# Fused attention and MLP block: where k's maxima are broadcast and where the fourth pair of q is turned

**Profile.** How to read it: one execution, slowest core, us unless ns; L and a number is a source line. 1 busy time by engine, 2 the same in 40 slices (tenths; PEclk the granted TensorE clock), 3 DMA queues, 4 the chain that set the end, 5 groups by cost and what they waited for, 6 DMA issues and landing times.

```text
span 1426.4 us, 20578 instructions
## 1 busy us (share of the span) xinstructions
PE 1376.7 (97%) x7545; PEld 1207.4 (85%) x7545; DVE 940.8 (66%) x1497; ACT 678.1 (48%) x1124; POOL 695.8 (49%) x504
## 2 busy tenths in 40 slices
PE   4999999999999999999999999999999999999997
PEld 4898989899998989898888888888888888888886
DVE  7777968787777878663345556745675565755554
ACT  5655555565555556543344334443354333543332
POOL 6583636364463736342484454734565345633320
PEclk9999999999999999999999999999999999999999
DMA  7523131313232232122432311141111511112111
GB/s 189 126 47 98 38 92 35 85 40 86 57 68 75 55 88 53 36 89 64 161 89 69 116 53 60 59 147 60 60 40 50 177 45 45 60 47 102 59 45 59
DMA packets 202558, 107.87 MB, mean 76 GB/s; under 512 B 138560, under 2 KB 179648, under 8 KB 201472
## 3 DMA queue, kind: packets, MB, share of 16 engines
q1 hardware_dynamic: 198464, 106.06, 26.0%
q10 hardware_dynamic: 4032, 0.98, 0.4%
HBM read 88.12 MB, written 18.87 MB: 75 GB/s over the span
## 4 chain that ended last, share of the span: by engine, by line
PE 84%; DVE 7%; POOL 4%; ACT 2%; issue 1%; SPq 1%; ACTq 1%; DMA 0%; DVEq 0%
PE psum L749 16%; PE psum L993 9%; PE psum L995 9%; PE psum L994 9%; PE psum L927 7%; PE psum L930 7%; PE psum L929 7%; PE psum L737 3%; PE psum L739 3%; PE psum L738 3%; PE psum L724 2%; DVE qT_lo L1889 1%; POOL q_full L1630 1%; PE psum L918 1%; PE psum L919 1%
## 5 line engine op out<-in xcount | busy, mean ns | idle before, releaser
L1615 POOL TENSOR_TENSOR w_lo<-w_full,w_hi 128x768 fp32r<-128x768 f32 (+1 forms) x72 | 177.5, 2468 | 160.7 <-ACT w_hi L1175 160.0
L2099 DVE TENSOR_TENSOR r_buf<-psum,r_buf 128x512 f32<-128x512 f32 x260 | 178.8, 689 | 79.6 <-PE psum L995 72.7
L993 PE MATMUL psum<-hid_hi,w_hi 128*128 128x512 f32 x576 | 225.4, 391 | 0.2 <-DVE hid_lo L2071 0.2
L995 PE MATMUL psum<-hid_hi,w_lo 128*128 128x512 f32 x576 | 224.3, 389 | 0.0
L994 PE MATMUL psum<-hid_lo,w_hi 128*128 128x512 f32 x576 | 224.1, 389 | 0.0
L1175 ACT ACTIVATE hid_full<-psum 128x512 f32<-128x512 f32 x128 | 76.9, 601 | 231.7 <-PE psum L930 231.7
L927 PE MATMUL psum<-ub_hi,w_hi 128*128 128x512 f32 x448 | 176.2, 393 | 0.0
L930 PE MATMUL psum<-ub_hi,w_lo 128*128 128x512 f32 x448 | 174.5, 390 | 0.0
L929 PE MATMUL psum<-ub_lo,w_hi 128*128 128x512 f32 x448 | 174.4, 389 | 0.0
L1402 ACT ACTIVATE hid_hi<-hid_full 128x512 fp32r<-128x512 f32 x128 | 79.7, 632 | 145.3 <-DVE hid_full L2089 118.1
L2071 DVE SCALAR_TENSOR_TENSOR hid_lo<-hid_full,hid_hi 128x512 fp32r<-128x512 f32 x128 | 92.6, 724 | 58.3 <-ACT hid_hi L1402 58.2
(11 more groups left out here) (174 smaller groups left out, 3368.3 us busy)
## 6 DMA issues: line engine op xcount, KB each, us to landing
w_full<-in_moe_w_ch SPq DMA_DIRECT2D x40, 512.0 KB, 3.6
w_full<-in_moe_w_ch SPq DMA_DIRECT2D x40, 256.0 KB, 2.7
v_full<-in_v SPq DMA_DIRECT2D x64, 128.0 KB, 2.7
u_scratch<-us SPq DMA_DIRECT2D x32, 256.0 KB, 2.0
r_buf<-u_scratch SPq DMA_DIRECT2D x16, 512.0 KB, 9.1
out_dram<-obuf SPq DMA_DIRECT2D x8, 1024.0 KB, 7.4
k_full<-in_k SPq DMA_DIRECT2D x62, 128.0 KB, 2.7
q_full<-in_q SPq DMA_DIRECT2D x60, 128.0 KB, 2.6
```

The source lines that it names most:

```text
L993: mm(o, w2_hi[:, s, r, wc], hid_hi[:, s, r, ch], start=(fresh and r == 0), stop=False)
L995: last = mm(o, w2_lo[:, s, r, wc], hid_hi[:, s, r, ch], start=False, stop=(full and r == 1))
L1615: return nc.gpsimd.tensor_tensor(o, a, hi.bitcast(F32), ALU.subtract)
L2099: ve.tensor_tensor(r[:, n, ch, :], psum[:, n, :], r[:, n, ch, :], ALU.add).then_inc(e_ready.sem, 1)
```

**Timings so far.**

| | before |
|---|---|
| median of 3 runs | 1427.16 us (1426.01 to 1427.4) |
| profiled execution: own time, span | 1429.15 us, 1426.4 us |
| granted TensorE clock, mean | 0.994 |
| TensorE busy | 1376.7 us (97%) |
| VectorE busy | 940.8 us (66%) |
| GpSimd busy | 695.8 us (49%) |
| ScalarE busy | 678.1 us (48%) |

**Computes.**

```python
# attention with separate softmaxes, per head (8 batches, 8 heads, 576 tokens, 64 features)
q_s = exp(q - max(q, -1));  q_s /= sum(q_s, -1) + 1e-9
k_s = exp(k - max(k, 2));   k_s /= sum(k_s, 2) + 1e-9
kv  = einsum('bhsd,bhse->bhde', k_s, v)
x   = einsum('bhsd,bhde->bhse', q_s, kv)          # then heads side by side: (8, 576, 512)
# gated MLP
u, v = split(gelu(x @ w_in));  v_n = layernorm(v) * g_ln
gated = u * (w_sg @ v_n + b_sg)
y = x + gated @ w_out
# second block: low rank token mixing, then a wide MLP
u2 = y + (y.T @ U @ V).T
out = u2 + relu(u2 @ w_ch1) @ w_ch2
```

**Change tried.**

`kmax_B` moves from behind `y_t(b, 1)` and `qT(n, 1)` into `y_t(b, 1)`, ahead of its last contraction tile. `qT(n, 3)` moves ahead of `kv(n, 3)` and writes slot 2 in place of slot 0; it no longer waits for y_lo 1, and TensorE waits for its qT_lo ahead of `y(b, 3)`, whose banks are those of slot 2. `x(n, 1)` now waits for y_lo 1. The lists of ScalarE, GpSimd and VectorE are reordered around these.

```diff
-QT_SLOT = (1, 1, 1, 0)
+QT_SLOT = (1, 1, 1, 2)
@@ y_t (TensorE)
                 for kk in range(KT):
-                    if kk == 1 and inner is not None:
-                        inner()
+                    if m == 1 and kk == 1 and n is not None:
+                        kmax_T(n, 1)
+                    if m == 1 and kk == 3 and n is not None:
+                        kmax_B(n, 1)
@@ batch (TensorE)
                 y_t(b, 0)
-                y_t(b, 1, None if last else lambda: kmax_T(n, 1))
+                y_t(b, 1, n)
                 if not last:
                     qT(n, 1, (qTl_ready.sem, qTl_ready.done(n, 0)))
-                    kmax_B(n, 1)
...
                 y(b, 2)
                 if not last:
+                    qT(n, 3)
                     kv(n, 3)
-                    qT(n, 3, (yl_ready.sem, yl_ready.done(b, 1)))
                     x(n, 0)
+                    pe.wait_ge(qTl_ready.sem, qTl_ready.done(n, 3))
                 for i in range(3, TT):
                     y(b, i)
                 if not last:
-                    for m in range(1, KT):
-                        x(n, m, (yl_ready.sem, yl_ready.done(b, 2)) if m == 2 else None)
+                    x(n, 1, (yl_ready.sem, yl_ready.done(b, 1)))
+                    x(n, 2, (yl_ready.sem, yl_ready.done(b, 2)))
+                    x(n, 3)
@@ batch (ScalarE)
+                if not last:
+                    k_exp(n, 2)
                 y_t_out(b, 1, first)
                 if not last:
                     qT_h(n, 1)
+                    k_exp(n, 3)
                     q_exp(n, 2)
-                    k_exp(n, 2)
-                    k_exp(n, 3)
...
                 y_h(b, 0)
+                if not last:
+                    qT_h(n, 2)
                 y_h(b, 1)
                 if not last:
-                    qT_h(n, 2)
+                    qT_h(n, 3)
                 y_h(b, 2)
                 if not last:
                     kv_h(n, 3)
-                    qT_h(n, 3)
                     x_h(n, 0)
@@ batch (GpSimd)
+                    k_lo_(n, 2)
                     q_sub(n, 2)
-                    k_lo_(n, 2)
-                    q_mul(n, 2)
                     q_sub(n, 3)
                     k_lo_(n, 3)
+                    q_mul(n, 2)
                     q_mul(n, 3)
@@ batch (VectorE)
                     k_colmax(n, 1)
-                    q_max(n, 2)
...
                     k_sub(n, 2)
                     k_sub(n, 3)
+                    q_max(n, 2)
                     qT_l(n, 1)
+                    q_max(n, 3)
                     q_sum(n, 2)
-                    q_max(n, 3)
                     q_sum(n, 3)
                     kv_inv(n, 2)
                     kv_l(n, 2)
...
                 y_l(b, 0)
+                if not last:
+                    qT_l(n, 2)
+                    kv_inv(n, 3)
+                    qT_l(n, 3)
                 y_l(b, 1)
                 if not last:
-                    qT_l(n, 2)
+                    kv_l(n, 3)
                 y_l(b, 2)
                 if not last:
-                    kv_inv(n, 3)
-                    kv_l(n, 3)
-                    qT_l(n, 3)
                     x_l(n, 0)
```

More of the change, by code:

```diff
@@ L791, in gating, with y_t @@
                 last.then_inc(gate_done.sem, 1)
-            def y_t(b, m, inner=None):
+            def y_t(b, m, n=None):
                 if m == 0:
```

**Effect.** Faster: a run takes 0.66% less time than it did.

| | before | after |
|---|---|---|
| median | 1427.2 us (1426.01 to 1427.4, 4 runs) | 1417.93 us (1416.63 to 1418.58, 4 runs) |
| profiled execution: own time, span | 1429.15 us, 1426.4 us | 1416.63 us, 1414.8 us |
| granted TensorE clock, mean | 0.994 | 0.998 |
| TensorE busy | 1376.7 us | 1374.3 us |

The ratio is 0.9934, with a 95% interval of 0.9922 to 0.9946: 9.3 us less. The difference of the two spans, 11.6 us, is larger, since 2.9 us of it had already built up ahead of the first place that the change touches (the first `kmax_T` of pairs 2 and 3 in the loop part starts at 102.8 us before and 99.9 us after). Up to there the trace of before holds stretches at the lower clock level (0.77 from 30 to 45 us, 0.89 from 100 to 110 us) and that of after holds none.

The account below looks back on a forecast made before the run. TensorE was taken to bound the batch stage: 2.2 us of waits less 1.1 us that stay gives 1.1 us per batch, 7 x 1.1 = 8 us. The forecast was 1420 us, range 1416 to 1426 us.

Parts of the forecast that it names:

- The main mechanism: Batch stage: q 3 turned ahead of kv 3, so ScalarE can copy q 3 at about 579.6 us.
- TensorE bounds the batch: Batch stage: TensorE is busy 97% of the span, with short waits once per batch; removing them gains at best about 15 us.
- TensorE waits 0.27 us ahead of the first x: Start of x in each batch: 0.27 us counted with waits of 1.4 + 0.5 us, about 2.2 us per batch.
- 1.1 us a batch stay: Each of seven batches: of 2.2 us of TensorE waits, 1.1 us remain after the change.
- the turn fills the 0.5 us wait for kv_lo: Ahead of kv 3: the turn of q 3, 0.6 us long, fills TensorE's 0.53 us wait for kv_lo.
- 0.7 us of waiting stay ahead of y 3: TensorE reaches its new wait at about 581.1 us, so some 0.7 us of waiting stay.
- 0.3 us stay at x 2 for the later y_lo: At x 2, whose bank is freed by a later y_lo: perhaps 0.3 us more of waiting.
- the earlier broadcast makes k and both q multiplies ready sooner: Maxima broadcast about 1 us sooner: second k_lo at 573.3 to 574.8 us, both q multiplies by about 577.4 us.
- The counter-case: GpSimd: pair 3's q late, turn of q 2 waits 1 to 2 us, 1434 us; chance of slower 0.08.

Follow-up runs that it names:

- the turn alone: Kernel before with only the fourth turn moved: q 3 turned ahead of kv 3 into slot 2, broadcast and GpSimd's list unchanged; 1413.88 us, ratio 0.9903.
- without the add: Whole change with the 1e-9 add ahead of the reciprocal left out for all pairs, q's sum inverted directly; 1413.72 us, ratio to before 0.9903.

**Why the prediction was right.**

The forecast was 1420 us, in 1416 to 1426 us, from 1.1 us less in each of seven batches. Measured were 1417.93 us, 9.3 us less, and 1.23 us less per batch period, 7 x 1.23 = 8.6 us. The main mechanism was forecast and is shown; that the size came so near is luck, since several terms were off with opposite signs.

- Main cause, forecast and shown. The fourth pair of q is turned ahead of the fourth kv product, in banks that are free by then. With that alone on the kernel before, it took 1413.9 us instead of 1426.8 us, and the batch period fell by 1.64 us; TensorE's waits in the loop fell from 9.8 to 1.6 us in five batches, 1.64 us a batch. With the turn put back in the whole change it took 1427.8 us. Order and banks are needed together: the whole change with the early turn in the old banks took 1432.7 us, the kernel before with the late turn in the new banks 1439.2 us.
- That TensorE bounds the batch, and that a wait taken away there comes back in full: right; for the whole change, for the turn alone and for the rest of the change alone (the earlier broadcast and the order of k and q on the other engines), the change of the waits and that of the period agree within 0.15 us a batch, the gap ahead of x 0 counted in.
- That TensorE waits 0.27 us ahead of the first x, and so 2.2 us per batch: misread. The 0.27 us stand in the row of TensorE's weight load; the row of the multiply beside it shows no idle time, and the waits before were 1.43 + 0.53 = 1.96 us. In the kernel before:

```profile
580.92 0.56 PE L724 MATMUL psum<-qT_hi,kv_hi 128*128 128x320 f32 x2
580.92 0.30 PEld L724 LDWEIGHTS psum<-qT_hi,kv_hi 128*128 128x128 f32 x2 [0.27 <-DVE qT_lo L1889]
```

- That 1.1 us a batch stay: the waits named for it, 0.7 and 0.3 us, add up to 1.0 us.
- That the turn fills the 0.5 us wait for kv_lo: right, the wait is gone.
- That 0.7 us of waiting stay ahead of y 3: a missed size, none stayed. Counted from the start of y 0, the forecast had TensorE at this wait after 4.9 us (581.1 less 576.24) and qT_lo ready after 5.7 us. With the turn alone it was 5.2 us for TensorE and 5.1 us for qT_lo, so the forecast had TensorE too early and qT_lo too late. With the whole change both came 0.5 us later, at 5.7 us (571.19 and 571.14 less 565.49), since q 3 did.
- That 0.3 us stay at x 2 for the later y_lo: right, 0.31 us.
- That the earlier broadcast makes k and both q multiplies ready sooner, q 3 by 577.4 us: the failed step. GpSimd still idled, 1.46 us ahead of the subtraction of q 3's maximum, for VectorE's maximum and, ahead of that, the DMA that brings q 3. That DMA waits for the turn of q 1, which the earlier broadcast does not bring forward. The second k_lo did not come 1.5 us sooner but 0.4 us: it ended 0.07 us behind the start of y 0 before (576.31 against 576.24 us) and 0.34 us ahead of it after (565.15 against 565.49 us). And with q 2's multiply now behind it, GpSimd is busy when VectorE adds 1e-9 to q 3's sum, and the add took 1.12 us instead of 0.17 us. q 3's multiply ended 0.53 us later against y 0 instead of sooner, and TensorE waited 0.42 us for it. In all, broadcast and list orders cost 0.33 us a batch on the kernel before and 0.41 us on top of the turn; at most 0.36 us of the delay of q 3's multiply is the held add, the time that GpSimd idled for it, and which other part of the new orders costs what stays open.
- The counter-case, q late on GpSimd and a turn waiting for it: the mechanism is there, at the turn of q 3 and not of q 2, at 0.4 us and not 1 to 2 us.

So the 1.1 us came near the 1.23 us measured by luck: 0.7 us of waiting did not stay, while 0.27 us of the waits to be won was not there, the other part of the change added 0.4 us at the turn of q 3, and 0.15 us came new ahead of x 0.

**What to carry to other kernels.**

When a product waits for a subtraction of its operand, look for a turn or a transpose that can stand ahead of the wait, and ask first which banks are free at that time: here the new order in the old banks and the new banks in the old order each made the kernel slower, and together they gave 1.64 us a batch. Bringing k's preparation forward was worth nothing here, since q 3, next on the same engines, still came by a DMA that starts no sooner. And a change of several such moves is best timed in parts: here the smaller part took back a quarter of what the larger gave.

**What the runs showed of the hardware.**

A VectorE instruction on ten numbers a partition can last as long as the GpSimd instruction beside it. The add `qsume` (one source, SBUF to SBUF) took 0.17 us where GpSimd was idle; begun during a GpSimd instruction it took 0.61, 0.98 and 1.12 us, ending 0.03 us behind that instruction each time (563.65 against 563.62 us, 571.96 against 571.93 us, 566.40 against 566.37 us). The rows are the kernel before, and then the whole change:

```profile
570.36 1.57 POOL L1615 TENSOR_TENSOR k_lo<-k_full,k_hi 128x640 fp32r<-128x640 f32 x1 [2.11 <-ACT k_full L1180]
570.98 0.98 DVE L1884 TENSOR_SCALAR qsume<-qsum 128x10 f32<-128x10 f32 x1
```

```profile
562.36 1.26 POOL L1635 TENSOR_TENSOR q_full<-q_full,qmax 128x640 f32<-128x640 f32 x1 [1.46 <-DVE qmax L1883]
563.04 0.61 DVE L1889 TENSOR_SCALAR qsume<-qsum 128x10 f32<-128x10 f32 x1
```

A reciprocal of the same shape was not held: without the add, it ran in 0.22 us while GpSimd multiplied.

```profile
564.35 2.48 POOL L1641 TENSOR_TENSOR q_full<-q_full,qinv 128x640 f32<-128x640 f32 x2
564.52 0.22 DVE L1889 RECIPROCAL qinv<-qsum 128x10 f32<-128x10 f32 x1
```

The same holds for all 32 of each in the kernel before (shortest, median and longest in ns): the add varies from 0.17 to 2.38 us, the reciprocal does not.

```profile
L1884 DVE TENSOR_SCALAR qsume<-qsum x32: 172/534/2376, 16.6 to 576.4; 128x10 f32<-128x10 f32 x32
L1886 DVE RECIPROCAL qinv<-qsume x32: 216/216/219, 16.8 to 576.6; 128x10 f32<-128x10 f32 x32
```

The Trainium skill says, in "SBUF — State Buffer", section "SBUF: two separate sides", that VectorE and GpSimd share one pair of SBUF ports, as an exclusive lock for the whole instruction, and that a VectorE instruction in a two-port mode waits while GpSimd holds it. The trace of the add agrees, with its end 0.03 us behind GpSimd's; that the add ran in such a mode is not shown by any run here.

Stretches at the lower clock level came with the longest waits. In the kernel with the new banks and the old order TensorE waited 2.3 us in each batch, and in three of five batches the granted clock was 0.98; in the last of them it was 0.50 of full speed, 1.2 GHz, from 591 to 594 us, right behind the wait that ended at 590.76 us. Those batches took 79.1 us against 77.6 us for the two at 1.00. With the early turn in the old banks TensorE also waited 2.3 us in each batch, and four of five batches were at 0.98. In the kernel before, with waits of up to 1.4 us, and with the turn alone, with 0.3 us, the loop's clock was 1.00 throughout. So a wait can cost more than its length; that it is the wait that brings the clock down is argued from this order of events, and no run tests it alone.
